# Linear attention and two MoE layers: order of the first loads and weight pieces, and idle products on TensorE ahead of block 0

### What does this kernel compute?

```python
# attention: batch 4, heads 4, seq 1088, head_dim 32, r = 8
def phi(x):                                   # 64 features of a row
    a = einsum('rd,bhsd->bhsr', S1, x); b = einsum('rd,bhsd->bhsr', S2, x)
    return einsum('bhsi,bhsj->bhsij', a, b).reshape(*x.shape[:-1], r * r)
q_p, k_p = phi(q), phi(k)
kv = einsum('bhsf,bhsd->bhfd', k_p, v);  z = sum(k_p, axis=2)
attn = einsum('bhsf,bhfd->bhsd', q_p, kv) / (einsum('bhsf,bhf->bhs', q_p, z)[..., None] + 1e-6)
x = attn.transpose(0, 2, 1, 3).reshape(4352, 128)
# layer 1: d_ff = 1536
xn = x / sqrt(mean(x * x, -1) + 1e-6) * rms_g
g = xn @ w_gate
x = (g * sigmoid(g) * (xn @ w_val)) @ w_out
# layer 2: soft mixture, 8 experts x 4 slots, F = 1024
logits = x @ phi                              # softmax over tokens (d) and over slots (c)
slot_out = relu((d.T @ x) @ w1[e]) @ w2[e]
return c @ slot_out
```

### What does the change do?

- On SyncE the two small projection matrices are loaded ahead of the gain vector, and the queries of batch 0 ahead of its values.
- On ScalarE and GpSimd the pieces of the three weights are split in another order: two pieces of w_gate, then one of w_val, one of w_out, and so on; ScalarE copies the values after all three key factors instead of after the first.
- On VectorE the features of block 0 are computed ahead of the last third of the key products. On TensorE the transposes of those features go ahead of the last third of the moments.
- On TensorE, at five places ahead of block 0, products of the identity with itself (128x128x128) are added, whose result nobody reads: 5, 5, 2, 18 and 6 of them.

```diff
--- before.py
+++ after.py
@@ -318,10 +318,10 @@
 
         @block.sync
         def _(sp):
+            sp.dma_start(s_12[0:R, :], S1).then_inc(s_srep_loaded, 16)
+            sp.dma_start(s_12[R:2 * R, :], S2).then_inc(s_srep_loaded, 16)
             sp.dma_start(s_rep[2 * R:2 * R + 1, :, :].rearrange("p h d -> p (h d)"), rms_g.rearrange("(a d) -> a d", a=1))\
                 .then_inc(s_srep_loaded, 16)
-            sp.dma_start(s_12[0:R, :], S1).then_inc(s_srep_loaded, 16)
-            sp.dma_start(s_12[R:2 * R, :], S2).then_inc(s_srep_loaded, 16)
 
             def by_head(dst, src, h, done):
                 sp.dma_start(dst[h * D:(h + 1) * D, :], src[h, 0:TM * P, :].rearrange("(u n) d -> u (n d)", u=D))\
@@ -335,9 +335,9 @@
 
             for h in range(H // 2):
                 by_head(k_in[0], k[0], h, k_loaded[0])
-            load_values(0)
             for h in range(H):
                 by_head(q_in, q[0], h, s_q_loaded)
+            load_values(0)
             sp.dma_start(w_raw[0], w_gate).then_inc(s_wg_loaded, 16)
             sp.dma_start(w_raw[1], w_val).then_inc(s_wv_loaded, 16)
             sp.dma_start(w_raw[2].rearrange("p (c d) -> p c d", c=C),
@@ -402,15 +402,16 @@
                 pool.wait_ge(s_msq_ready, j + 1)
                 pool.tensor_tensor(rstd[:, 0:nt], msq[:, 0:nt], mhalf[:, 0:nt], ALU.pow).then_inc(s_rstd_ready, 1)
 
-            for x in range(2):
-                split_lo(0, x, wgh, wgl, s_wg_hi, s_wg_lo)
-            for x in range(2):
-                split_lo(1, x, wvh, wvl, s_wv_hi, s_wv_lo)
+
+            split_lo(0, 0, wgh, wgl, s_wg_hi, s_wg_lo)
+            split_lo(0, 1, wgh, wgl, s_wg_hi, s_wg_lo)
+            split_lo(1, 0, wvh, wvl, s_wv_hi, s_wv_lo)
+            split_lo(2, 0, woh, wol, s_wo_hi, s_wo_lo)
+            split_lo(1, 1, wvh, wvl, s_wv_hi, s_wv_lo)
             inverse_rms(0)
 
             pool.wait_ge(s_xn_ready, 1)
-            for x in range(2):
-                split_lo(2, x, woh, wol, s_wo_hi, s_wo_lo)
+            split_lo(2, 1, woh, wol, s_wo_hi, s_wo_lo)
             split_lo(0, 2, wgh, wgl, s_wg_hi, s_wg_lo)
             split_lo(1, 2, wvh, wvl, s_wv_hi, s_wv_lo)
             split_lo(2, 2, woh, wol, s_wo_hi, s_wo_lo)
@@ -545,16 +546,18 @@
 
             for x in range(NG):
                 key_factors(x)
-                if x == 0:
-                    values(0)
-            for x in range(NG):
-                split_hi(0, x, s_wg_loaded, wgh, s_wg_hi)
+            values(0)
+            split_hi(0, 0, s_wg_loaded, wgh, s_wg_hi)
+            split_hi(0, 1, s_wg_loaded, wgh, s_wg_hi)
             features_T(0)
-            for x in range(NG):
-                split_hi(1, x, s_wv_loaded, wvh, s_wv_hi)
+            split_hi(1, 0, s_wv_loaded, wvh, s_wv_hi)
+            split_hi(2, 0, s_wo_loaded, woh, s_wo_hi)
+            split_hi(1, 1, s_wv_loaded, wvh, s_wv_hi)
             squares(0)
-            for x in range(NG):
-                split_hi(2, x, s_wo_loaded, woh, s_wo_hi)
+            split_hi(2, 1, s_wo_loaded, woh, s_wo_hi)
+            split_hi(0, 2, s_wg_loaded, wgh, s_wg_hi)
+            split_hi(1, 2, s_wv_loaded, wvh, s_wv_hi)
+            split_hi(2, 2, s_wo_loaded, woh, s_wo_hi)
             act.wait_ge(s_gcol_ready, 1)
             scaled_T(0, 0)
             whole_block(0, 0, first=True)
@@ -806,9 +809,10 @@
             for g in range(NG):
                 keys_T(g)
             queries_T(0, 0, 0)
-            for g in range(NG):
+            for g in range(NG - 1):
                 key_products(g)
             features(0)
+            key_products(NG - 1)
             head_moments(0)
             attention(0)
             mean_square(0)
@@ -883,12 +887,19 @@
 
                 return [(slice(x * SR, (x + 1) * SR), slice(t * P + x * SR, t * P + (x + 1) * SR)) for x in range(2)]
 
+            def keep_clock(n, bk):
+
+                for _ in range(n):
+                    mm(bk[:, 0:P], ident[:, :], ident[:, :])
+
             pe.wait_ge(s_const_ready, 4)
+            keep_clock(5, bank[3])
             pe.wait_ge(s_srep_loaded, 48)
             pe.wait_ge(s_srep_ready, 1)
             pe.transpose(bank[7][:, 0:2 * R + 1], s_rep[:, :, :].rearrange("p h d -> p (h d)"),
                          ident[0:2 * R + 1, 0:2 * R + 1])\
                 .then_inc(s_srepT_ps, 1)
+            keep_clock(5, bank[3])
             pe.wait_ge(s_sblk_ready, H)
 
 
@@ -1010,10 +1021,10 @@
                             ins = mm(kab_b(G)[rows, t * AB:(t + 1) * AB], kT[:, tok], s_blk[:, :, :])
                     ins.then_inc(s_kab_ps, 1)
 
-            def moments(b):
+            def moments(b, groups=range(NG)):
                 pe.wait_ge(s_vaug_ready, b + 1)
                 for pairs in (((0, 1),) if b == 0 else ((0,), (1,))):
-                    for g in range(NG):
+                    for g in groups:
                         pe.wait_ge(s_kp_ready, NG * b + g + 1)
                         for t in range(G3):
                             for hp in pairs:
@@ -1022,7 +1033,8 @@
                                     ins = mm(mom_b(b)[x * FT:(x + 1) * FT, hp, :], kp[g][:, t, h * FT:(h + 1) * FT],
                                              v_aug[:, G3 * g + t, 2 * hp:2 * hp + 2, :],
                                              start=(g == 0 and t == 0), stop=(g == NG - 1 and t == G3 - 1))
-                ins.then_inc(s_kmom_done, 1)
+                if NG - 1 in groups:
+                    ins.then_inc(s_kmom_done, 1)
 
             def whole_block(j, odd, nb, first=False, last=False):
 
@@ -1063,11 +1075,15 @@
 
 
             key_projections(0, 0)
+            keep_clock(2, bank[3])
             projections(0)
-            moments(0)
+            moments(0, range(NG - 1))
             features_T(0)
+            moments(0, range(NG - 1, NG))
             attention(0, 0)
+            keep_clock(18, bank[2])
             normalised_T(0)
+            keep_clock(6, bank[2])
             whole_block(0, 0, 0, first=True)
             for b in range(1, B):
                 whole_block(b * 2 - 1, 1, b)
```

### Where does the old version spend its time?

One profiled execution on the slowest core, in us unless ns is written; L12 is line 12 of the kernel. 1 busy time (PEld: TensorE's weight loads), 2 busy tenths in 40 slices (PEclk: granted clock), 3 DMA queues, 4 the chain that ended last, 5 costly groups with the idle time before them and its releaser, 6 DMA issues.

```text
span 316.1 us, 6395 instructions
## 1 busy us (share of the span) xinstructions
PE 291.0 (92%) x2555; PEld 235.5 (75%) x2555; DVE 219.4 (69%) x431; ACT 168.6 (53%) x320; POOL 29.8 (9%) x49
## 2 busy tenths in 40 slices
PE   1555999999999999999999999999999999998984
PEld 1544787888887888888888788888888788896463
DVE  4542888696778786967696878597678667875244
ACT  1452565555565665356556563566545656657422
POOL 1238001000100010001600100010001000000000
PEclk9995999999999999999999999999999999999995
DMA  7999100000002000000020001999000000000007
GB/s 191 330 238 190 50 20 1 2 2 0 2 0 66 3 0 2 2 3 0 0 68 0 3 0 9 372 355 324 10 2 1 0 2 0 0 2 2 2 4 283
DMA packets 18736, 20.09 MB, mean 64 GB/s; under 512 B 3345, under 2 KB 15378, under 8 KB 18706
## 3 DMA queue, kind: packets, MB, share of 16 engines
q1 hardware_dynamic: 18034, 19.29, 20.8%
q10 hardware_dynamic: 672, 0.39, 0.5%
HBM read 17.45 MB, written 2.23 MB: 62 GB/s over the span
## 4 chain that ended last, share of the span: by engine, by line
PE 84%; DVE 6%; ACT 2%; issue 2%; DMA 2%; SPq 1%; POOL 1%; DVEq 0%; ACTq 0%; POOLq 0%
PE bank L880 78%; PE bank L914 2%; DMA q_in<-in_q 2%; PE bank L941 2%; DVE hl L738 1%; DVE hid L732 1%; PE bank L963 1%; POOL wvl L398 1%; PE bank L1131 1%; ACT silu L495 1%; SPq L327 1%; ACT area L464 1%; DVE area L705 1%; DVE area L689 0%; DVE ssq L696 0%
## 5 line engine op out<-in xcount | busy, mean ns | idle before, releaser
L732 DVE TENSOR_TENSOR hid<-bank,silu 128x512 f32<-128x512 f32 (+1 forms) x108 | 71.1, 658 | 59.3 <-PE bank L880 35.4
L495 ACT ACTIVATE silu<-bank 128x512 f32<-128x512 f32 (+1 forms) x108 | 61.8, 573 | 76.6 <-PE bank L880 75.7
L738 DVE TENSOR_TENSOR hl<-hid,hh 128x512 fp32r<-128x512 f32 (+1 forms) x108 | 70.3, 651 | 0.1
L503 ACT ACTIVATE hh<-hid 128x512 fp32r<-128x512 f32 (+1 forms) x108 | 64.9, 601 | 1.7 <-DVE hid L732 1.7
L880 PE MATMUL bank<-xh,wgh 128*128 128x512 f32 (+1 forms) x108 | 43.3, 401 | 1.6 <-DVE xl L711 1.6
L880 PE MATMUL bank<-hh,woh 128*128 128x512 f32 (+1 forms) x108 | 44.1, 408 | 0.4 <-DVE hl L738 0.4
L880 PE MATMUL bank<-xh,wvl 128*128 128x512 f32 (+1 forms) x108 | 41.3, 383 | 0.0
L880 PE MATMUL bank<-xh,wgl 128*128 128x512 f32 (+1 forms) x108 | 41.2, 382 | 0.0
L880 PE MATMUL bank<-xh,wvh 128*128 128x512 f32 (+1 forms) x108 | 41.2, 382 | 0.0
L880 PE MATMUL bank<-xl,wgh 128*128 128x512 f32 (+1 forms) x108 | 41.2, 381 | 0.0
L880 PE MATMUL bank<-hh,wol 128*128 128x512 f32 (+1 forms) x108 | 41.1, 380 | 0.0
(11 more groups left out here) (131 smaller groups left out, 339.8 us busy)
## 6 DMA issues: line engine op xcount, KB each, us to landing
area<-in_moe_w SPq DMA_DIRECT2D x1, 4096.0 KB, 14.0
area<-in_moe_w SPq DMA_DIRECT2D x8, 512.0 KB, 6.1
y_nat<-in_v SPq DMA_DIRECT2D x4, 512.0 KB, 7.5
q_in<-in_q SPq DMA_DIRECT2D x16, 128.0 KB, 2.9
out<-area SPq DMA_DIRECT2D x8, 256.0 KB, 2.2
area<-in_k SPq DMA_DIRECT2D x14, 128.0 KB, 6.7
area<-in_moe_w_gate SPq DMA_DIRECT2D x1, 768.0 KB, 7.1
area<-in_moe_w_val SPq DMA_DIRECT2D x1, 768.0 KB, 8.6
```

The lines of the kernel that those rows point to most:

```text
L495: act.activation(silu[n][:, 0:w], gate_b[n][:, 0:w], ACT.Silu).then_inc(s_silu_ready, 1)
L503: act.activation(hh[m % NH][:, 0:w], hid[m % 2][:, 0:w], ACT.Copy).then_inc(s_hh_ready, 1)
L732: dve.tensor_tensor(hid[n][:, 0:w], val_b[n][:, 0:w], silu[n][:, 0:w], ALU.mult).then_inc(s_hid_ready, 1)
L738: dve.tensor_tensor(hl[m % NH][:, 0:w], hid[m % 2][:, 0:w], hh[m % NH][:, 0:w].bitcast(F32), ALU.subtract).then_inc(s_hl_ready, 1)
```

### What were the times without the change?

| | before |
|---|---|
| median of 3 executions | 318.31 us (318.26 to 319.44) |
| the profiled execution, its own time | 318.23 us |
| its span in the profile | 316.1 us |
| TensorE busy, share of the span | 291.0 us, 92% |
| VectorE / ScalarE / GpSimd busy | 219.4 / 168.6 / 29.8 us |
| chain that ended last: share of TensorE | 84% |
| the chain, queries' load | 2% |
| first layer-1 product of block 0 starts | 28.46 us from the start of the span |

### Did it help?

The edit saved 1.2% of the run time.

The kernel after took 314.43 us median (313.13 to 316.01, 4 executions), the kernel before 318.28 us beside it (317.7 to 319.44): ratio 0.9882, 95% interval 0.9855 to 0.9909. Repeated on another occasion it took 314.86 us against 318.12 us, ratio 0.9882 (0.9851 to 0.9913); one execution of the repeat, 317.54 us, counts as slow and is left out of that ratio.

A forecast was written before the change was run, and what follows sets the result against it. The prediction took the queries' load to bound the start and TensorE to set the pace from block 0. Gains of 1.7 (attention), 0.5 and 1.5 us (clock), less 0.4 us, gave 3.3 us: 315.0 us, range 313.2 to 316.9 us.

The forecast's parts named there:

- The loads: Before block 0, queries loaded ahead of values: landings roughly trade places, queries near 9.3 us, values near 11.4 us.
- The start of the attention: On TensorE ahead of block 0: attention starts at 18.0 us instead of 19.74 us, a gain of 1.7 us.
- The midpoint between slow and fast moments: Attention start taken as 18.0 us, between 18.7 us with slow moments and 17.1 us with fast ones.
- From the attention to the scaled rows: After attention starts: chain unchanged except TensorE's clock, less 0.4 us for a weight piece awaited on ScalarE ahead of the squares.
- The clock: TensorE from 24 to 32 us: holding 2.4 GHz saves about 0.5 us on four transposes, 1.5 us on large products.
- The way to the other side: Behind attention: 18 slow idle products end near 26 to 27 us, delaying normalised rows; about 320 us; chance of slower 0.04.
- The sum: Whole kernel: 1.7 + 0.5 + 1.5 = 3.7 us, less 0.4 us, gives a gain of 3.3 us, 315.0 us.

### Why was the prediction right, with two terms mis-sized and one left out?

The forecast was 315.0 us; the kernel took 314.43 us, and 314.86 us in a repeat, against 318.28 and 318.12 us before. The main causes of the gain are two: the queries land at 8.57 us instead of 11.38 us, and idle products behind the attention keep TensorE at 2.4 GHz into block 0. Queries first, alone in the kernel before, gave 2.4 us (315.77 against 318.19 us). The late idle products took the new orders alone from 316.54 to 313.70 us. A third part of the change works against them: with the old order of the weight pieces and all else kept the kernel took 312.20 us instead of 314.86 us.

- **The loads.** The prediction had queries near 9.3 us and values near 11.4 us. They came at 8.57 and 10.49 us. Right in kind, and earlier than thought.
- **The start of the attention.** Predicted 18.0 us, a gain of 1.7 us. It was 15.93 us, a gain of 3.8 us (15.78 us in a second trace), and this is the first mis-sized term: the values came 0.9 us earlier than assumed, and the first moments took 34 ns each instead of 59 ns. The midpoint between slow and fast moments was no case that occurs; in the traces they take 34 ns or 54 to 61 ns each.
- **From the attention to the scaled rows.** The prediction called this chain unchanged and took off 0.4 us for a piece of the output weights awaited on ScalarE. This is the second mis-sized term. The stretch from the start of the attention to the end of the scaled rows grew from 8.67 us (19.74 to 28.41) to 10.55 us (15.93 to 26.48), by 1.9 us. On ScalarE the squares waited 1.30 us (result ready at 18.44 us, squares at 19.74 us, since ScalarE stood before the weight piece until 18.66 us). But the chain that ended last went over GpSimd, which the prediction does not name: a low piece of the output weights and one of `w_val` stand ahead of the inverse square root there, they ended at 21.89 us, and it started at 22.00 us. So with the squares on time it would still have waited. With the old order of pieces both waits vanished (squares 0.03 us after the result, inverse square root at 19.30 us) and the stretch took 8.20 us. With the new order it took 0.7 to 2.0 us more than that, the low clock's share taken out, in the six traces with fast moments.
- **A masked gain.** The cost grew with the gain: the earlier the attention, the longer its chain waits for a load that lands at 17.0 to 18.8 us. Added to the orders, the 12 early idle products started the attention 1.26 us earlier (15.72 against 16.98 us) and block 0 only 0.14 us earlier, and the time stayed (316.57 against 316.54 us). That they matter once the piece is out of the way is likely and not shown: a kernel with the squares first and without them had its attention at 17.64 us and took 313.81 us, against 312.78 us with them, but its late idle products were also of another form.
- **The clock.** Predicted 0.5 us for the transposes and 1.5 us for the large products. The second came in full: block 0 started 1.53 us earlier (28.46 to 26.93 us) and the projections inside it 3.05 us earlier (37.73 to 34.68 us), the difference being products at 2.4 GHz. The first did not come in the first trace of the kernel after, where TensorE stood 2.50 us behind its idle products, the clock was 0.91 and then 0.66, and the transposes took 1.12 us; in the second trace it stood 1.44 us, the clock was 1.00, and they took 0.66 us.
- **The way to the other side.** It asked for idle products at the low clock or 0.4 us each. The 18 took 4.29 us, 0.24 us each, and ended at 21.31 us, 2.5 us before they could delay anything. The other six, behind the transposes, did run at the low clock in the first trace (0.41 us each) and held block 0 back by 0.45 us.
- **The last stores.** The prediction has the gain reach the end unchanged and no term for this. From the last result on VectorE to the end of the span the kernel before took 3.2 us, the kernel after 4.7 and 4.9 us in its two traces: 1.5 and 1.65 us lost, with one store issue of 1.80 and 1.43 us in them, where before had 0.54 us at most.
- **The sum.** 3.3 us predicted, 3.85 and 3.26 us measured, and the agreement is luck in good part. In the second trace the attention brought 4.0 us instead of 1.7 us, the weight pieces took 0.8 us instead of 0.4 us, the clock brought the 2.0 us forecast, and the last result on VectorE came 5.05 us earlier; the last stores took 1.65 us of it. In the first trace the attention brought 3.8 us, the weight pieces took 1.9 us and the six idle products 0.4 us, the clock brought 1.5 us and the last stores took 1.5 us; some 0.65 us more were gained later in the kernel, and no term explains them. Reading which load the reordered pieces wait for (the output weights, last of the three in the list) against the *new* time of the attention, on ScalarE and on GpSimd, would have shown the first two.

What stays open: in five of fourteen traces one store issue near the end took 1.35 to 1.80 us instead of 0.54 us at most, and just those five show 21 code-load packets on one queue instead of 20. All five have 36 or 42 idle products, but two kernels with 36 have 20 packets and no long issue, and these two are the ones with the squares ahead of the output weights; so the length of TensorE's program alone does not decide it. A part of what the old order of pieces gains, 1.4 us in the traces, lies in these last stores, and whether the order brings that about is not shown. Fewer, wider idle products had no long issue and took 313.96 against 314.86 us, a difference within the spread. That the code load holds up the issue was not shown.

### What carries over to other kernels?

When an engine works through a list in order, a piece that waits for a late load should stand behind the steps of the critical chain that pass through the same engine, however early its own reader wants it, and each engine that the load feeds has to be looked at: here pieces of the last-landing weights stood ahead of the squares on ScalarE and ahead of the inverse square root on GpSimd, and cost 0.7 to 2.0 us at the start. Judge such a place by the time at which the chain will arrive after the change, not by that of the old profile. Where TensorE waits some us just ahead of a long run of products, products without use in the wait can be worth more than the wait itself (2.8 us here); six more of them brought nothing. And compare the end of the last computation as well as the time: here 1.5 us were lost behind it.

### What did the runs show of the hardware?

- A tiny operation on VectorE ended with GpSimd's running piece. The mean (128x4, SBUF to SBUF) ended within 0.04 us of the end of that piece in the six traces with the new weight order and fast moments: at 21.92 us beside a piece from 20.62 to 21.89 us, 0.81 us long; with no piece running it took 0.17 us. The Trainium skill, page "SBUF — State Buffer", section "SBUF: two separate sides", says that VectorE, in a two-port mode or with two inputs in SBUF, and GpSimd share a port pair as an exclusive lock held for the whole instruction; these times agree, though no run shows in which mode the mean ran. The reduction ahead of it (128x512, one input) took 0.69 us beside such a piece as without one. The wait of the mean cost little by itself, since the inverse square root stood behind the same piece on GpSimd.
- Moments of the same shape took 34 ns or 54 to 61 ns per instruction. In the two traces with idle products and late queries they took 54 and 61 ns with the granted clock at 0.57 and 0.51 from 12 to 16 us. In the five traces without early idle products the clock is recorded as 1.00 there, yet they were slow in four (57 to 61 ns) and fast in one (34 ns); with early idle products and queries first they were fast in all seven. So the granted clock recorded for the first 16 us does not tell the pace in the traces without early idle products.
- The same load of the output weights landed between 17.0 and 18.8 us in the traces with queries first, a spread of its own of 1.8 us at the start of the kernel.
- The code-load queue moved 0.34 MB in 21 packets, 16 KB each. The Trainium skill, page "Runtime: NRT & Kernel Launch", section "Instruction fetch mechanics", says that engines refill their code in 16 KiB blocks; the size agrees.
